# Reading attention's q token by token instead of in runs of four tokens

**Profiler page.** How to read it: one execution, slowest core, us unless ns; L and a number is a source line. 1 busy time by engine, 2 the same in 40 slices (tenths; PEclk the granted TensorE clock), 3 DMA queues, 4 the chain that set the end, 5 groups by cost and what they waited for, 6 DMA issues and landing times.

```text
span 1986.5 us, 31780 instructions
## 1 busy us (share of the span) xinstructions
PE 1952.4 (98%) x11251; PEld 1795.5 (90%) x11251; DVE 1242.0 (63%) x1893; ACT 854.4 (43%) x1545; POOL 629.5 (32%) x829
## 2 busy tenths in 40 slices
PE   6899999999999999999999999999999999999999
PEld 6899999999889889998889988999888998899988
DVE  6887787887876456554455555655446655465553
ACT  5755555555344334443344433444334443344431
POOL 6521212112333333333333333333333333333330
PEclk9999999999999999999999999999999999999999
DMA  9622222233422112221522211222152221122211
GB/s 211 134 62 69 59 67 62 65 128 128 159 82 73 58 63 74 74 69 59 197 83 72 70 61 63 74 73 70 58 195 86 71 70 61 63 74 73 69 58 42
DMA packets 118204, 167.80 MB, mean 84 GB/s; under 512 B 33392, under 2 KB 66672, under 8 KB 118128
## 3 DMA queue, kind: packets, MB, share of 16 engines
q1 hardware_dynamic: 98288, 113.42, 19.0%
q0 software_dynamic: 18240, 52.97, 8.3%
q10 hardware_dynamic: 1600, 0.39, 0.1%
HBM read 151.01 MB, written 15.73 MB: 84 GB/s over the span
## 4 chain that ended last, share of the span: by engine, by line
PE 77%; DVE 8%; ACT 4%; DMA 3%; issue 3%; POOL 3%; SPq 1%; ACTq 0%; DVEq 0%; POOLq 0%
PE ps L1579 12%; PE ps L1581 12%; PE ps L1580 12%; PE ps L1706 12%; PE ps L1707 12%; PE ps L1705 12%; DMA up_raw<-in_moe_w 2%; PE ps L1652 2%; PE ps L1653 2%; PE ps L1654 2%; DVE up_lo L1082 1%; DVE up_lo L1087 1%; ACT up_hi L729 1%; POOL up_raw L613 1%; DMA up_raw<-in_moe_w_in 1%
## 5 line engine op out<-in xcount | busy, mean ns | idle before, releaser
L1579 PE MATMUL ps<-set_b,up_hi 128*128 128x384 f32 x1456 | 489.4, 336 | 5.5 <-ACT kept L763 2.2
L1581 PE MATMUL ps<-set_b,up_lo 128*128 128x384 f32 x1456 | 487.1, 335 | 0.0
L1580 PE MATMUL ps<-set_b,up_hi 128*128 128x384 f32 x1456 | 486.9, 334 | 0.0
L588 POOL DMA_DIRECT2D up_raw<-in_moe_w x276 | 200.3, 730 | 450.5 <-DVE up_lo L1087 418.6
L1579 PEld LDWEIGHTS ps<-set_b,up_hi 128*128 128x128 f32 x1456 | 273.4, 188 | 11.8 <-ACT kept L763 3.3
L1580 PEld LDWEIGHTS ps<-set_b,up_hi 128*128 128x128 f32 x1456 | 273.4, 188 | 2.9
L1581 PEld LDWEIGHTS ps<-set_b,up_lo 128*128 128x128 f32 x1456 | 273.3, 188 | 0.0
L1302 DVE SCALAR_TENSOR_TENSOR acc<-ps,P,acc 128x512 f32<-128x512 f32 x126 | 94.6, 750 | 281.9 <-PE ps L1707 281.9
L725 ACT ACTIVATE up_hi<-up_raw 128x768 fp32r<-128x768 f32 x120 | 101.2, 843 | 365.6 <-DMA up_raw<-in_moe_w 313.0
L607 POOL TENSOR_TENSOR up_raw<-up_raw 128x256 f32<-128x256 f32 x120 | 90.2, 752 | 429.4 <-DVE up_lo L1082 429.2
L1705 PE MATMUL ps<-dn,h 128*128 128x512 f32 x576 | 224.4, 390 | 1.4 <-DVE dn L1092 1.4
(11 more groups left out here) (134 smaller groups left out, 3413.3 us busy)
## 6 DMA issues: line engine op xcount, KB each, us to landing
dn_raw<-in_moe_w SPq DMA_DIRECT2D x192, 256.0 KB, 2.6
up_raw<-in_moe_w POOLq DMA_DIRECT2D x92, 256.0 KB, 3.1
up_raw<-in_moe_w POOLq DMA_DIRECT2D x184, 128.0 KB, 2.8
dn_raw<-in_moe_w_out SPq DMA_DIRECT2D x48, 256.0 KB, 2.7
xs<-ring SPq DMA_DIRECT2D x28, 384.0 KB, 2.9
set_b<-xs SPq DMA_DIRECT2D x12, 768.0 KB, 5.6
up_raw<-in_moe_w_in SPq DMA_DIRECT2D x24, 256.0 KB, 2.7
up_raw<-in_moe_w_in SPq DMA_DIRECT2D x48, 128.0 KB, 2.7
```

The costliest lines, as they stand in the source:

```text
L588: pool.dma_start(up_raw[:, at * 256:at * 256 + width].rearrange("p (k f) -> p k f", f=128), w1_v[ds(e, 1), :, kt, f * 128:(f + 1) * 128].r ...
L1579: nc.tensor.matmul(dst, ah, bh, start=first and kt == 0, stop=False, skip_group_check=True)
L1580: nc.tensor.matmul(dst, ah, bl, start=False, stop=False, skip_group_check=True)
L1581: last = nc.tensor.matmul(dst, al, bh, start=False, stop=kt == 1, skip_group_check=True)
```

**Timings so far.**

| of the kernel before | value |
|---|---|
| time, median of 3 | 1989.9 us |
| the profiled execution: its time, its span | 1988.14 us, 1986.5 us |
| TensorE busy over the span | 1952.4 us (98%) |
| hardware queue q1 over the whole span | 113.42 MB in 19.0% of the time of 16 DMA engines |
| weights loaded in the first 110 us | 10 loads of 256 KB and 8 of 128 KB |
| waits of the sync queue at L428 (load of q) for GpSimd's copy, first 75 us | 6.6 us in 7 waits |
| first wait of TensorE for a load | 6.4 us |
| TensorE busy from 110 to 240 us | 127.96 of 130 us |

**Computes.**

```python
B, H, S, D = q.shape                        # 4, 8, 576, 64
# q_c, k_c, v_c: (B, H, 9, 64, 64), chunks of 64 tokens
scores = scale * np.matmul(q_c, k_c.transpose(0, 1, 2, 4, 3))
scores = scores - np.max(scores, axis=-1, keepdims=True)
attn = np.exp(scores)
attn = attn / (np.sum(attn, axis=-1, keepdims=True) + 1e-09)
out = np.matmul(attn, v_c)
x = out.transpose(0, 2, 1, 3).reshape(B * S, H * D)      # 2304 x 512
h = x @ w_in; x = (h - np.tanh(h)) @ w_out               # d_ff 2048
# then 8 experts: out += P[:, e:e+1] * (np.maximum(x @ w1[e], 0) @ w2[e])
```

**Change tried.** q is loaded like k: one token of one head at a time, straight into its tile. The staging buffers, GpSimd's `pair_heads` and the semaphore `q_paired` are gone. The load of q for step i now waits until the turn of step i - 3 has been done (it writes the third of three buffers), where before it waited for GpSimd's copy of step i - 2. Since the tokens now lie in the tile in another order, q's transposes write 128 neighbouring columns of PSUM each, where before they wrote every fourth column.

```diff
@@ -134,8 +134,6 @@
             taken[0] += n
             assert taken[0] <= 2 * SETS
             return attn[:, taken[0] - n:taken[0]]
-
-        q_runs = [tmp[:, 512 * b:512 * (b + 1)].rearrange("p (h r) -> p h r", h=2) for b in range(2)]
 
 
         q_in = [carve(FULL).rearrange("p (c h) -> p c h", h=128) for _ in range(3)]
@@ -247,10 +245,9 @@
         ident_made = sem("ident_made")
         zeroed = sem("zeroed")
         gate_loaded = sem("gate_loaded")
-        q_loaded = [sem("q_loaded0"), sem("q_loaded1")]
+        q_loaded = [sem(f"q_loaded{x}") for x in range(3)]
         k_loaded = [sem(f"k_loaded{x}") for x in range(3)]
         tail_loaded = [sem("tail_loaded0"), sem("tail_loaded1")]
-        q_paired = sem("q_paired")
         v_loaded = [sem(f"v_loaded{x}") for x in range(3)]
         turned = sem("turned")
         copied = sem("copied")
@@ -422,12 +419,12 @@
         @block.sync
         def _(sp):
             def load_q(i):
-                (j, b), par = STEP[i], i % 2
-                wait(sp, q_paired, i - 1)
+                j, b = STEP[i]
+                wait(sp, turned, i - 2)
                 for h in range(2):
-                    sp.dma_start(q_runs[par][:, h, :],
-                                 q[b, 2 * j + h, 0:FULL, :].rearrange("(p c) d -> p (c d)", c=RUN)
-                                 ).then_inc(q_loaded[par], 16)
+                    sp.dma_start(q_in[i % 3][:, :, h * HD:(h + 1) * HD],
+                                 q[b, 2 * j + h, 0:FULL, :].rearrange("(c p) d -> p c d", p=128)
+                                 ).then_inc(q_loaded[i % 3], 16)
 
             def load_k(i):
                 j, b = STEP[i]
@@ -560,12 +557,6 @@
 
         @block.gpsimd
         def _(pool):
-            def pair_heads(i):
-                pool.wait_ge(q_loaded[i % 2], 32 * (i // 2 + 1))
-                wait(pool, turned, i - 2)
-                pool.tensor_copy(q_in[i % 3].rearrange("p c (h d) -> p h c d", h=2),
-                                 q_runs[i % 2].rearrange("p h (c d) -> p h c d", c=RUN)).then_inc(q_paired, 1)
-
             def scale_probs(i):
                 p3 = prob[i % 2].rearrange("p (c s) -> p c s", s=CH)
                 pool.wait_ge(row_sum, 3 * i + 3)
@@ -631,14 +622,11 @@
             pool.affine_select(out=ident, in_=ident, compare_op=ALU.not_equal, fill=1.0, base=0,
                                pattern=[[-1, 128]], channel_multiplier=1).then_inc(ident_made, 1)
 
-            pair_heads(0)
             for i in range(STEPS + 3):
                 if i == 2:
                     pool.wait_ge(zeroed, 3)
                 if i >= 3:
                     scale_probs(i - 3)
-                if i + 1 < STEPS:
-                    pair_heads(i + 1)
                 if 2 <= i < STEPS + 2:
                     load_v(i - 2)
                 for u, x in MIX_AT.get(i, ()):
@@ -769,8 +757,6 @@
                 nc.scalar.activation(tmp_a, src, ACT.Tanh).then_inc(tanh_a, 1)
 
             def tanh11(i, n):
-                if i == n == 0:
-                    act.wait_ge(q_paired, STEPS)
                 tanh_into_a(i, n, C11, kept11, c11_made)
 
             def tanh12(i, n):
@@ -1526,13 +1512,12 @@
                 last = None
                 wait(pe, copied, 2 * s)
                 if s < STEPS:
-                    pe.wait_ge(q_paired, s + 1)
+                    pe.wait_ge(q_loaded[s % 3], 32 * (s // 3 + 1))
                     pe.wait_ge(k_loaded[s % 3], 32 * (s // 3 + 1))
                     j, b = STEP[s]
                     pe.wait_ge(tail_loaded[j % 2], 64 * (j // 2 + 1))
                     for c in range(RUN):
-                        nc.tensor.transpose(T_ps[:, 0, :].rearrange("p (t c) -> p c t", c=RUN)[:, c, :],
-                                            q_in[s % 3][:, c, :], ident)
+                        nc.tensor.transpose(T_ps[:, 0, c * 128:(c + 1) * 128], q_in[s % 3][:, c, :], ident)
                     for c in range(RUN):
                         nc.tensor.transpose(T_ps[:, 1, c * 128:(c + 1) * 128], k_in[s % 3][:, c, :], ident)
                     last = nc.tensor.transpose(TAIL_ps[:, 0:128], tail_in[j % 2][:, b, :], ident)
```

**Forecast.** The prediction took loads to bound attention, TensorE and GpSimd close behind. Slower q loads cost 8 us, the freed GpSimd returns about 1, giving about 7 us more: 1997 us, 8 times in 10 between 1986 and 2006 us.

**Effect.** Change in run time: +0.24%.

The changed kernel took 1995.1 us, the median of 11 runs (1993.5 to 1998.2), against 1991.5 us for the kernel before, now measured in 11 runs on the same chip (1987.6 to 1994.4). The ratio is 1.0024, with a 95% interval of 1.0016 to 1.0032: slower by 4.8 us (3.2 to 6.4). The executions that were profiled lie far out on either side, 1988.14 us before and 1997.71 us after, so their difference in span (1986.5 to 1996.0 us) is about twice the measured one.

What follows compares the result with a forecast made beforehand.

Steps and rivals of the forecast that it cites:

- the loads bound this stretch, with TensorE and GpSimd close behind: Attention, 20 to 60 us: loads set the pace, DMA share 1.08 and 1.11, with TensorE and GpSimd nearly as busy.
- 15.8 us more DMA work, of which half counts: Attention's q loads in 256-byte pieces: 15.8 us more on 16 DMA engines, counted as 8 us lost because packets overlap.
- about 1 us back from the freed GpSimd: Attention without GpSimd's 16 copies: only about 1 us gained, since TensorE and VectorE have little slack.
- what attention loses reaches the end whole: After attention: its loss passes undiminished to the kernel's end, as TensorE is busy 128 of 130 us afterwards.

**Why the prediction was right, with its terms too large.**

The forecast was 1997 us, 7 us slower, in a range of 1986 to 2006 us; measured were 1995.1 us and 4.8 us slower (3.2 to 6.4). The direction and the cause held, two terms of the sum were mis-sized, and a part of the loss came by a way that the prediction did not name.

**The main cause.** Reading q in 256-byte instead of 1,024-byte pieces makes the DMA engines, already full in attention, take longer for the same bytes. That alone, with the staging buffers and GpSimd's copy kept, slowed the kernel by 3.6 us (1.8 to 5.4); the whole change cost 4.8. With the pieces put back to 1,024 bytes and the copy still left out, the ratio to before was 1.0007 (0.9998 to 1.0016); that kernel leaves the two heads unpaired, so its values are not the reference's, while its instructions and shapes are those of the changed kernel. The clearest pair is the one with five buffers for q and no copy: 1.0031 (1.0018 to 1.0043) with 256-byte pieces, 0.9997 (0.9985 to 1.0010) with 1,024. So five buffers in place of three gave nothing back to the small pieces, nor did issuing a part of k from a second queue (1.0042).

**The step "the loads bound this stretch, with TensorE and GpSimd close behind".** It held. Between 20 and 60 us the changed kernel's DMA engines were nearly as full as before (a share of 1.03 and 1.02 against 1.08 and 1.11) and moved 194 and 187 GB/s in place of 206 and 224. The other half of the sentence held too: when k's pieces were made larger in the kernel before, only 2.6 us (0.8 to 4.4) were gained.

**The term "15.8 us more DMA work, of which half counts".** It was too large. 12,288 more packets for the same 10.64 MB raised the hardware queue's share of the first 80 us from 66.0% to 81.0%, which is 12.0 us on all 16 engines (0.150 x 80), and to 77.3% with the copy kept, 9.0 us. The reverse test agrees: 30 of k's loads, taken from 256 to 1,024 bytes a piece in the kernel before, lowered the share by 9.6 points, 7.7 us. The estimate took for 256-byte pieces the rate that was left after weights and q had been booked at the rate of the whole span; a likely reason, not tested, is that the weights too moved more slowly in that stretch of full engines, so that too much was laid on the small pieces. Half of 12.0 us is 6.0, and the first feed-forward matmul moved from 74.2 to 80.6 us, 6.4 us, in the two profiled executions. The half was a guess all the same, and the times, which rest on 11 runs each, say 4.8 us; that the sum came within some 2 us of them is in part luck. The Trainium skill, in "DMA: Bandwidth & Descriptors", section "Why small descriptors are slow (HBM only)", gives a packet an overhead of about 3 cycles on top of 8 for 256 bytes. By that figure q alone would cost an estimated 44 against 35 cycles for 1,024 bytes, a quarter more; measured was a rise of the whole queue's share by 17% to 23%, though q is only 4.2 of its 10.64 MB, so here the small pieces cost clearly more than that figure, with the overlap of packets counted in.

**The term "about 1 us back from the freed GpSimd".** It was not shown. GpSimd's scaling of the probabilities now waits 27.0 us for VectorE instead of 9.0, so much of the freed time was spent idle. With 1,024-byte pieces and no copy the kernel was 1.4 us slower with three buffers (0.4 faster to 3.2 slower) and 0.6 us faster with five (3.0 faster to 2.0 slower): no gain can be told from zero in either.

**The step "what attention loses reaches the end whole".** It is neither confirmed nor contradicted closely. The profiled pair is 6.4 us apart at the start of the feed-forward stage and 9.5 us at the end. How the last 3.1 us arise was not tested; part is a stretch from 93 to 98 us at a granted clock of 0.66, and the measured difference of all runs is smaller than both figures. In the traces of the six other kernels the distance to the kernel before at the end lies between 1.2 us less and 4.2 us more than at the start of that stage, so what follows attention varies by about as much as the change is worth.

**What the prediction left out.** It counted only the time of the loads. Of the 6.4 us by which attention grew in the profiled pair, only 2.3 are idle time of TensorE: its waits for loads grew by 3.5 us (13.7 against 10.2), and other waits became shorter. The other 4.1 us are a slower clock: up to the start of the feed-forward stage TensorE was busy 60.65 us in place of 56.59 with as many matmuls, because three steps of attention ran at about half speed where their like ran at full speed before, at some 1.5 us each. Two of the three come with waits for late loads; as far as the trace shows, the loads cost twice there, once as the wait and once as the clock. The third, at 14.96 us, does not, and its like ran at full speed in all seven other kernels, three of them with 256-byte pieces of q, so it is not shown to come from the pieces. How much clock is lost varies: the same busy time is 57.8, 57.9 and 59.8 us in the three other kernels with 256-byte pieces of q, and 56.4 us in each of the three other kernels that read q in 1,024-byte pieces, one trace of each.

**What to carry to other kernels.**

Before a staging copy is removed, ask what it pays for: here one copy of 0.66 us on GpSimd per step bought loads in pieces four times as large, and the DMA engines had less room than GpSimd. Where the DMA share is near 1, compare GB/s and packets for the same bytes; deeper buffers and a second issuing queue did not help here. And when the pieces were made larger for k as well, the next chain took over after 1.4 us, so price such a gain by what stands close behind.

**What the runs showed of the hardware that was not expected.**

The granted clock of TensorE fell after some of its waits for loads, and not after others of like length. Three stretches of the changed kernel (us, busy time and instructions of TensorE's matmuls and weight loads, VectorE, ScalarE and GpSimd, then granted clock, DMA share, GB/s):

```profile
34.00:40.00 6.00, 5.77 (x96) 5.28 (x97) 2.18 (x4) 2.26 (x4) 1.86 (x3) 0.72 1.07 188
40.00:52.00 12.00, 10.40 (x266) 9.20 (x264) 10.42 (x19) 10.51 (x17) 9.59 (x12) 1.00 0.96 185
52.00:57.00 5.00, 3.88 (x56) 3.59 (x58) 1.86 (x4) 1.43 (x2) 3.22 (x4) 0.66 1.25 202
```

The low stretches come with waits for k of 2.52 us (up to 34.23) and 2.43 us (up to 53.12). After the second the four transposes take 1.09 in place of 0.63 us: the lower of the two levels, 1.2 instead of 2.4 GHz. After the first they still take 0.63 us, and the matmuls are slow from 35.24 us on. With 256-byte pieces of q the clock also fell after a wait of 1.93 us (with the staging copy kept), of 3.48 us (with five buffers), and of 3.19 and 2.25 us (with a part of k issued by a second queue). It did not fall after 2.16 us with five buffers, nor after 2.26 us with 1,024-byte pieces and three buffers, nor in the kernel before, where the longest such wait after the first was 1.80 us. So the length of the wait alone does not tell. Nor is a row of 1.00 proof of full speed: from 14 to 18 us it reads 1.00 in both kernels, yet four transposes took 1.12 us in the changed one and 0.66 us before.

The issue of a load on the sync queue is not a fixed cost. From 29 us on, two loads of q with the same shape took between 1.06 and 3.13 us to issue in the changed kernel. With 1,024-byte pieces two loads took as little as 0.81 us in the kernel before, so a part may go with the pieces; why the rest varies was not tested.
